# Windowed attention and two MLPs on one core: the layout and order of the q, k and v loads

## What was changed

Double 4 and double 5 are now loaded as they lie and turned on TensorE too, so that all of batch 0 goes that way; fill of double 4 stands in the head, fill of double 5 in the MLP's third step. From batch 1 on, q and k are loaded for a whole sequence of four heads at a time: a group is sixteen DMAs of 72 KB that serve three doubles, and there are six groups in place of twenty doubles' loads. VectorE turns the columns of the double out of the group's buffer, the 64 columns of k ahead of the double with them, so that ScalarE's copy of them is gone from batch 1 on. A third v buffer is added, and v is asked for a double sooner. The constants, the order of sync's issues and the waits change with it.

```diff
@@ -25,7 +25,7 @@
...
 DOUBLES = BATCH * COLS * PAIRS // 2
-QK_BUFS, V_BUFS = 3, 2
+QK_BUFS, V_BUFS = 3, 3
 RING = 3 * CHUNK
...
@@ -40,7 +40,8 @@
...
 BLOCK = 32
-BLOCKS_IN = 2 * 8 * 16
+GROUP_IN = 2 * 8 * 16
+BATCH_DOUBLES = 2 * COLS
 W_SLOTS = 3
...
@@ -141,13 +142,20 @@
...
         staged = place("staged", A_STAGED, [P, 4, CHUNK])
-        v_second = place("v_second", A_STAGED, [P, V_BUFS, UB, 4 * HD])
-
+        v_second = place("v_second", A_STAGED, [P, 2, UB, 4 * HD])
+
+
+        k_nat = att("k_nat", [UQ // QT, QK_BUFS, QT, 4 * HD])
         q_nat = att("q_nat", [UQ // QT, QK_BUFS, QT, 4 * HD])
-        k_nat = att("k_nat", [UQ // QT, QK_BUFS, QT, 4 * HD])
-        q_blocks = place("q_blocks", A_ATT, [P, QK_BUFS, QT * 4 * HD])
-        k_blocks = place("k_blocks", A_ATT + QK_BUFS * QT * 4 * HD * 4, [P, QK_BUFS, QT * 4 * HD])
-        v_nat = att("v_nat", [P, V_BUFS, UB, 4 * HD])
+        v_nat = att("v_nat", [P, 2, UB, 4 * HD])
+        nat = QT * 4 * HD * 4
+        v_third = place("v_third", A_ATT + (QK_BUFS + 1) * nat, [P, UB, 4 * HD])
+
+
+        far, seq = (A_WC - A_ATT - (QK_BUFS - 1) * nat) // 4, SEQ * 4
+        q_blocks = [place("q_blocks0", A_WC + seq, [P, 2, SEQ]), place("q_blocks1", A_WC + 5 * seq, [P, 2, SEQ])]
+        k_blocks = [place("k_blocks0", A_WC + 3 * seq, [P, 2, SEQ]),
+                    place("k_blocks1", A_ATT + (QK_BUFS - 1) * nat, [P, 2, far])]
         q_t = att("q_t", [P, 2, 2, UQ])
...
@@ -360,17 +368,20 @@
...
                 self.qk_buf, self.qk_arrived = n % QK_BUFS, QK_IN * (n // QK_BUFS + 1) - (2 * 16 if n % QK_BUFS == 0 else 0)
-                if n < V_BUFS or not early:
-                    self.v, self.v_in = v_nat[:, n % V_BUFS, :, :], v_in[n % V_BUFS]
-                    self.v_loads = n // V_BUFS + (n < V_BUFS)
+                if early and n >= 2:
+                    self.v, self.v_in, self.v_loads = v_second[:, n % 2, :, :], v_second_in[n % 2], 1
                 else:
-                    self.v, self.v_in, self.v_loads = v_second[:, n % V_BUFS, :, :], v_second_in[n % V_BUFS], 1
+                    buf = n % 2 if n < BATCH_DOUBLES else n % V_BUFS
+                    self.v, self.v_in = v_nat[:, buf, :, :] if buf < 2 else v_third[:, :, :], v_in[buf]
+                    self.v_loads = 1 + n // FIRST_DOUBLES if n < BATCH_DOUBLES else n // V_BUFS + (1 if buf < 2 else -1)
+                self.nat_buf = QK_BUFS - 1 - self.qk_buf
+                self.natural = n < BATCH_DOUBLES
+                self.group = n % 2
                 self.slot = n % 2
                 self.early = early
-                self.fill_bank = n % 2 * 2
-                self.late = n - FIRST_DOUBLES + 1
-                self.blocks_arrived = BLOCKS_IN * ((n - FIRST_DOUBLES) // QK_BUFS + 1)
-                self.halos = sum(i // 2 % COLS > 0 for i in range(n + 1))
+                self.fill_bank = n % 2 * 2 if early else 2 if n == FIRST_DOUBLES else ATT_BANK
+                self.late = n - BATCH_DOUBLES + 1
+                self.group_arrived = GROUP_IN * (n // BATCH_DOUBLES)
                 self.score_banks = (GATE_BANK, ATT_BANK, 0) if n == 0 else (GATE_BANK if early else ATT_BANK,) * UB
...
@@ -438,7 +449,7 @@
...
             up_dmas(pool, 1)
-            pool.wait_ge(turned, 6)
+            pool.wait_ge(filled, FIRST_DOUBLES + 1)
             out_dma(pool, 1)
...
@@ -482,44 +493,49 @@
...
                 rows = slice(start + t * n, start + (t + 1) * n)
-                eng.dma_start(k_nat[:, buf, t, :].rearrange("p (h d) -> p h d", d=HD),
+                eng.dma_start(k_nat[:, QK_BUFS - 1 - buf, t, :].rearrange("p (h d) -> p h d", d=HD),
                               k[b, heads, rows, :].rearrange("h p d -> p h d")).then_inc(
                                   first_in if i == 0 and t == 0 else qk_in[buf], 16)
-        def load_blocks(eng, to, source, i):
-
-            b, col, buf, head = i // 2 // COLS, i // 2 % COLS, i % QK_BUFS, i % 2 * 4
-            rows = slice(col * UQ, (col + 1) * UQ)
-            for r in range(2):
-                for j in range(2):
-                    at = slice((2 * r + j) * BLOCK, (2 * r + j + 1) * BLOCK)
-                    for p in range(2):
-                        eng.dma_start(
-                            to[at, buf, p * UQ:(p + 1) * UQ].rearrange("c (t d) -> c t d", d=BLOCK),
-                            source[b, head + 2 * p + r, rows, j * BLOCK:(j + 1) * BLOCK].rearrange(
-                                "(t c) d -> c t d", c=BLOCK)).then_inc(blocks_in[buf], 16)
-
         def load_qk(eng, i):
-            if i < FIRST_DOUBLES:
-                load_q(eng, i)
-                load_k(eng, i)
-                return
-            if i - QK_BUFS < FIRST_DOUBLES:
-                eng.wait_ge(filled, i - QK_BUFS + 1)
-            else:
-                eng.wait_ge(q_turned, i - QK_BUFS - FIRST_DOUBLES + 1)
-                eng.wait_ge(k_turned, i - QK_BUFS - FIRST_DOUBLES + 1)
-            load_blocks(eng, q_blocks, q, i)
-            load_blocks(eng, k_blocks, k, i)
+            load_q(eng, i)
+            load_k(eng, i)
+
+        def load_group(eng, b, group):
+
+            if b > 1:
+                last = BATCH_DOUBLES * (b - 1) + 2 * (COLS - 1) + group - BATCH_DOUBLES + 1
+                eng.wait_ge(q_turned, last)
+                eng.wait_ge(k_turned, last)
+            elif group == 1:
+                eng.wait_ge(filled, FIRST_DOUBLES)
+            for to, source in ((q_blocks[group], q), (k_blocks[group], k)):
+                for r in range(2):
+                    for j in range(2):
+                        at = slice((2 * r + j) * BLOCK, (2 * r + j + 1) * BLOCK)
+                        for p in range(2):
+                            eng.dma_start(
+                                to[at, p, 0:SEQ].rearrange("c (t d) -> c t d", d=BLOCK),
+                                source[b, 4 * group + 2 * p + r, :, j * BLOCK:(j + 1) * BLOCK].rearrange(
+                                    "(t c) d -> c t d", c=BLOCK)).then_inc(blocks_in[group], 16)
         def load_v(eng, i):
...
             d = Double(i, early=i < FIRST_DOUBLES)
-            if i >= FIRST_DOUBLES:
-
-                eng.wait_ge(mixed, i - V_BUFS + 1 if i >= FIRST_DOUBLES + V_BUFS else i - FIRST_DOUBLES + 1)
+            if i > BATCH_DOUBLES + 2:
+
+                eng.wait_ge(mixed, i - V_BUFS + 1)
+            elif i == BATCH_DOUBLES + 2:
+
+                eng.wait_ge(filled, BATCH_DOUBLES)
+            elif i >= BATCH_DOUBLES:
+
+                eng.wait_ge(mixed, i - 1)
+            elif i >= FIRST_DOUBLES:
+
+                eng.wait_ge(mixed, i - FIRST_DOUBLES + 1)
             for j in range(UB):
...
@@ -593,16 +610,20 @@
...
             load_qk(sp, 5)
-            sp.wait_ge(turned, 6)
+            sp.wait_ge(filled, FIRST_DOUBLES + 1)
+            load_v(sp, FIRST_DOUBLES)
+            load_group(sp, 1, 0)
             load_weights(0)
...
                     i = s // 2 + FIRST_DOUBLES
-                    if i < DOUBLES:
-                        load_v(sp, i)
-                    if i + 2 < DOUBLES:
-                        load_qk(sp, i + 2)
+                    if i + 1 < DOUBLES:
+                        load_v(sp, i + 1)
+                    if i == FIRST_DOUBLES:
+                        load_group(sp, 1, 1)
+                    elif i < DOUBLES - 2 and i % BATCH_DOUBLES >= BATCH_DOUBLES - 2 and i >= BATCH_DOUBLES:
+                        load_group(sp, i // BATCH_DOUBLES + 1, i % 2)
                 t = prep_at(s - 1)
...
@@ -635,7 +656,12 @@
...
                     pe.wait_ge(qk_in[d.qk_buf], d.qk_arrived)
-                if d.n >= 2:
+                if d.n == FIRST_DOUBLES:
+                    pe.wait_ge(unfilled, d.n)
+                    pe.wait_ge(k_copied, d.n)
+                elif not d.early:
+                    pe.wait_ge(turned_out, 2 * d.n)
+                elif d.n >= 2:
                     pe.wait_ge(unfilled, d.n - 1)
...
@@ -649,7 +675,7 @@
...
                         pe.transpose(ps[:, d.fill_bank, at], q_nat[:, d.qk_buf, t, heads], ident[0:n, 0:n])
-                        mm = pe.transpose(ps[:, d.fill_bank + 1, at], k_nat[:, d.qk_buf, t, heads], ident[0:n, 0:n])
+                        mm = pe.transpose(ps[:, d.fill_bank + 1, at], k_nat[:, d.nat_buf, t, heads], ident[0:n, 0:n])
                 mm.then_inc(filled, 1)
...
@@ -660,15 +686,16 @@
             def score(d):
-                if d.early:
+                if d.natural:
                     pe.wait_ge(unfilled, d.n + 1)
                     pe.wait_ge(k_copied, d.n + 1)
-                    if d.n >= 1:
-                        pe.wait_ge(maxed, 2 * d.n)
                 else:
...
                     pe.wait_ge(k_turned, d.late)
+                if not d.early:
                     pe.wait_ge(turned_out, 2 * d.n)
+                elif d.n >= 1:
+                    pe.wait_ge(maxed, 2 * d.n)
                 for i in range(UB):
...
@@ -785,6 +812,8 @@
...
```

(47 more changed lines are left out.)

## What the kernel has to compute

```python
scores = scale * np.matmul(q, k.transpose(0, 1, 3, 2))
rel = pos[:, None] - pos[None, :]
scores = np.where((rel >= 0) & (rel < 64), scores, -1000000000.0)
attn = softmax(scores)
x = np.matmul(attn, v)                         # to (2304, 512)
x = (sigmoid(x @ w_gate) * (x @ w_val)) @ w_out    # 512 -> 1536 -> 512
out = ((x @ w_a) * (x @ w_b)) @ w_out2             # 512 -> 1536 -> 512
```

## Where the time went without the edit

| what | before |
|---|---|
| median of 3 runs | 938.68 us (937.51 to 940.49) |
| the profiled execution's own time | 939.19 us |
| span of the profiled execution | 937.4 us |
| granted TensorE clock, mean | 0.995 |
| PE busy | 922.8 us (98%) |
| DVE, ACT, POOL busy | 629.3 us, 463.9 us, 182.7 us |
| chain that ended last | PE 91%, SP queue 6%, DMA 1% |
| sync's DMA queue, 13 to 115 us | 39592 packets, 53.3% of 16 engines' time |
| DMA share, 60 to 108 us | 0.95 |
| SP's blocked issues of q | 160, median 442 ns each |
| PE idle, 0 to 30 us and 108 to 111.8 us | 8.46 us and 3.26 us |

### One profiled run, no edit

How to read it: one execution, slowest core, us unless ns; L and a number is a source line. 1 busy time by engine, 2 the same in 40 slices (tenths; PEclk the granted TensorE clock), 3 DMA queues, 4 the chain that set the end, 5 groups by cost and what they waited for, 6 DMA issues and landing times.

```text
span 937.4 us, 17090 instructions
## 1 busy us (share of the span) xinstructions
PE 922.8 (98%) x6181; PEld 855.0 (91%) x6181; DVE 629.3 (67%) x1316; ACT 463.9 (49%) x924; POOL 182.7 (19%) x270
## 2 busy tenths in 40 slices
PE   8899899999999999999999999999999999999998
PEld 6899888888888888888999999999999999999998
DVE  7589588576757658646657475858676757564757
ACT  7577585576657647633444335425253424334232
POOL 4153333323134233334332000000000000000000
PEclk9899999999999999999999999999999999999999
DMA  8789879877788857936773486667796666966663
GB/s 189 196 254 264 247 212 280 246 210 218 232 238 254 226 145 238 304 111 246 254 276 124 146 337 247 238 247 266 283 359 226 247 241 247 328 250 260 224 248 135
DMA packets 181604, 222.40 MB, mean 237 GB/s; under 512 B 115216, under 2 KB 136208, under 8 KB 179216
## 3 DMA queue, kind: packets, MB, share of 16 engines
q1 hardware_dynamic: 164576, 170.43, 56.4%
q0 software_dynamic: 15200, 50.34, 16.4%
q10 hardware_dynamic: 1744, 0.52, 0.2%
HBM read 178.78 MB, written 42.47 MB: 236 GB/s over the span
## 4 chain that ended last, share of the span: by engine, by line
PE 91%; SPq 6%; DMA 1%; issue 0%; DVE 0%; POOL 0%; POOLq 0%
PE ps L721 15%; PE ps L722 14%; PE ps L860 14%; PE ps L858 14%; PE ps L723 14%; PE ps L859 14%; SPq L497 3%; PE ps L713 2%; SPq L546 2%; PE ps L676 2%; SPq L526 1%; PE ps L689 1%; DMA v_nat<-in_v 1%; DMA v_second<-in_v 1%; PE ps L659 0%
## 5 line engine op out<-in xcount | busy, mean ns | idle before, releaser
L721 PE MATMUL ps<-x_hi,gv_hi 128*128 128x512 f32 (+2 forms) x488 | 179.8, 368 | 0.8 <-DVE neg_max L1205 0.8
L723 PE MATMUL ps<-x_hi,gv_lo 128*128 128x512 f32 (+2 forms) x488 | 179.1, 367 | 0.0
L722 PE MATMUL ps<-x_lo,gv_hi 128*128 128x512 f32 (+2 forms) x488 | 179.0, 367 | 0.0
L858 PE MATMUL ps<-xc,wc 128*128 128x384 f32 x504 | 170.2, 338 | 0.0
L859 PE MATMUL ps<-xc,wc 128*128 128x384 f32 x504 | 170.2, 338 | 0.0
L860 PE MATMUL ps<-xc,wc 128*128 128x384 f32 x504 | 170.2, 338 | 0.0
L1390 DVE TENSOR_TENSOR tt<-ps,tt 128x384 f32<-128x384 f32 x108 | 59.1, 555 | 83.5 <-PE ps L860 83.1
L243 POOL DMA_DIRECT2D w_raw<-in_moe_w_gate x60 | 45.8, 764 | 317.6 <-DVE wo_lo L1283 312.0
L860 PE MATMUL ps<-wc,hc_lo 128*128 128x256 f32 x378 | 106.9, 283 | 0.0
L858 PE MATMUL ps<-wc,hc_hi 128*128 128x256 f32 x378 | 106.9, 283 | 0.0
L859 PE MATMUL ps<-wc,hc_hi 128*128 128x256 f32 x378 | 106.9, 283 | 0.0
(11 more groups left out here) (114 smaller groups left out, 1666.5 us busy)
## 6 DMA issues: line engine op xcount, KB each, us to landing
wc<-wprep SPq DMA_DIRECT2D x54, 1024.0 KB, 6.9
wc<-wprep SPq DMA_DIRECT2D x54, 768.0 KB, 5.7
wprep<-p_out SPq DMA_DIRECT2D x18, 1792.0 KB, 7.1
w_raw<-in_moe_w_gate POOLq DMA_DIRECT2D x60, 256.0 KB, 3.8
w_raw<-in_moe_w_val POOLq DMA_DIRECT2D x60, 256.0 KB, 4.3
w_raw<-in_moe_w_out POOLq DMA_DIRECT2D x60, 256.0 KB, 4.7
v_nat<-in_v SPq DMA_DIRECT2D x58, 128.0 KB, 6.4
xr<-x_dram SPq DMA_DIRECT2D x3, 1536.0 KB, 10.6
```

What stands on the lines that cost most here:

```text
L721: pe.matmul(dst, w_h, m_h, start=first, stop=False)
L722: pe.matmul(dst, w_h, m_l, start=False, stop=False)
L723: return pe.matmul(dst, w_l, m_h, start=False, stop=last)
L858: pe.matmul(dst, s_h, m_h, start=opens, stop=False, skip_group_check=True)
```

## Measured

Faster: a run takes 1.2% less time than it did.

The changed kernel takes 928.38 us (median of 4 executions, 927.89 to 928.42) where the kernel before took 939.59 us (937.51 to 942.11, 4 executions): a ratio of 0.9878, 95% interval 0.9852 to 0.9905, or 11.2 us less. The profiled execution took 928.4 us with a span of 926.5 us, 10.9 us shorter than before.

What follows compares the result with a forecast made beforehand. The prediction took TensorE to bound the kernel: 938.7 less 11.9 us for both stops and their slow clock, plus 1.8 us of transposes and 1 us of new stops, gave 929.6 us, range 926.0 to 936.0.

Steps and rivals of the forecast that it cites:

- the first stop: About 25 to 29 us into the span, TensorE waits 3.8 us for double 3's v; forecast to go.
- TensorE bounds, and stops twice for v, 3.8 and 3.3 us: TensorE busy 922.8 of 937.4 us; waits for double 3's v and, ending the first MLP chunk, double 9's.
- Each stop is paid again in clock, 3.3 and 1.5 us: Lower granted clock behind both stops: half clock until about 36.3 us costs 3.3 us, 0.64 over 4.2 us costs 1.5 us.
- With double 4 loaded as it lies, double 3's v is issued 5.8 us sooner: In sync's queue, four issues replace sixteen, so this v comes 5.8 us sooner, against 3.8 us late.
- The second v is asked a double sooner, and sync has little left to issue there: At the first MLP chunk's end, double 9's v is asked earlier, so the 3.3 us stop should go.
- Sixteen transposes cost at most 1.8 us, new stops 1 us: Added on TensorE: transposes at most 0.11 us each, 1.8 us together; 1 us allowed for small stops in the head.
- The burst of two large groups: Rival: two groups, about 12.7 us each, due by some 66 us, delay double 7 and weights: 942 us; chance of slower 0.07.

Runs made afterwards that it cites:

- a kernel whose profiled execution had a stop of 1.4 us: The changed kernel with double 3's v issued only after TensorE has turned double 2: 930.96 us, ratio to the kernel before 0.9921.
- order alone was changed: Kernel before with double 3's v ahead of double 4's q and k, later v a double sooner, VectorE's double 4 turn last in head: 934.85 against 939.13 us.

## Review

### Why the prediction was right, and where its reasons fell short

The measured outcome, 11.2 us less (ratio 0.9878), has two causes, two stops of TensorE that are gone, and each was shown by itself. The main one is the first stop: turning doubles 4 and 5 (a double is four heads of 192 positions) on TensorE, alone, brought the kernel from 941.06 to 931.59 us (ratio 0.9916, 0.9888 to 0.9944). The second is asking v a double sooner: alone it brought 939.13 to 934.69 us. The two together, with q and k of every later double still loaded in blocks of one double, sixteen issues each, and with the two v buffers, took 928.20 us, as the whole change does (928.38 us). The single gains, 9.5 and 4.4 us, add up to more than the 11.2 us: the kernel before had medians from 939.13 to 941.06 us in the different comparisons, and on top of the turn the sooner v was worth 931.59 - 928.20 = 3.4 us.

**TensorE bounds, and stops twice for v, 3.8 and 3.3 us.** Right: both waits are gone from the profile after, and idle time fell by 8.2 us in all. The forecast called the second one double 9's; it was double 8's, by the order of sync's v loads and of the mixes. Right ahead of that v, four loads of the second MLP's weights (4.3 us) stood behind the sixteen block issues, which the forecast did not name.

**Each stop is paid again in clock, 3.3 and 1.5 us.** Right for the kernel before: its mean clock was 0.995, after it is 1.000, and 0.005 of 937.4 us is 4.7 us. As a fixed price of a stop it is wrong. With the turn on TensorE alone the same 3.3 us stop stood at 105 us, the clock behind it was 1.00, and the kernel lost only the 3.2 us of the stop; other executions of that kernel reached 934.56 us at a mean clock of 0.996. The Trainium skill ("TensorE: Matmul & The Clock Gate", Part 1) says that the slow clock is the default state and that activity releases it, and that the number of matmuls which run slow at a kernel's start differs between runs of one kernel. The 0.50 behind the first stop agrees with the default state; that the outcome varies behind a stop in mid kernel as well is what the two outcomes behind the same 3.3 us show.

**With double 4 loaded as it lies, double 3's v is issued 5.8 us sooner, more than it was late, and the first stop goes.** Right about the queue: that v was issued at 16.63 us in place of 21.68, 5.1 us sooner, and the stop went. The reason was incomplete, for it left out VectorE, which in the kernel before waited 1.8 us for double 4's blocks, until 25.1 us, with low parts of weights that TensorE needs next behind them in its order. The v wait lay over this and hid about 1.1 us (an estimate, from low parts ready at 26.9 us and a mix that could have ended at 25.8 us). That both loads matter shows when the same v is put ahead of double 4's sixteen block issues and nothing else is changed: the kernel took 939.89 us against 939.13, because the blocks came 4.4 us later and TensorE stopped 5.7 us for those low parts. The change removes both waits at once. With double 4 turned on TensorE, VectorE only copies a finished bank and waits for no DMA. The forecast did not count this second wait, and it was in part luck that the change happened to remove it too. How much of the first stop's gain is due to v and how much to the blocks was not separated.

**The second v is asked a double sooner, and sync has little left to issue there.** The first half is enough by itself: asked sooner, with two buffers, the stop went, even with sixteen issues for each double still in the queue. The second half is neither needed nor refuted. Sync's queue made shorter by 24 issues, with v asked at its old step, left the stop at 3.3 us, because TensorE had gained as much as sync. The groups shorten it by more at that place, and with v at its old step they were not run.

**Sixteen transposes cost at most 1.8 us, new stops 1 us.** Both somewhat high: the transposes took 0.08 us each, 1.3 us, and the new waits came to 0.4 us while 1.5 us of old small waits in the head went. Together these two put the forecast 0.5 + 2.1 = 2.6 us too low in gain, and the 0.7 us not accounted for goes the other way: that is how 9.1 us were forecast where the spans differ by 10.9 us and the medians by 11.2 us.

**The burst of two large groups may hold double 7 back.** It did not: VectorE waited for no blocks after the change, though the DMA share was 0.98 from 36 to 60 us and 1.05 from 60 to 100 us. (The 8 and 5 us of this case added to 929.6 us make 942.6 us; 942 was written.) The groups also brought nothing beyond the sooner v. The Trainium skill ("DMA: Bandwidth & Descriptors", the section Bandwidth) calls transfers under 64 KB, measured there for loads that GpSimd issues, dominated by their descriptors, which would speak for DMAs of 72 KB over those of 24 KB. Here sync issues them, a packet is 128 bytes in both, and a packet of sync's queue took 22.9 ns on average without the groups and 22.4 ns with them (from 13 to 115 us: 40370 packets in 56.6% of 16 engines' time, and 42346 in 58.0%), so the larger DMAs were hardly cheaper to move. The times, 928.20 and 928.38 us, say little on this, since TensorE waits for no block in either kernel.

### What to carry to other kernels

A wait in the profile may lie over another that ends before it. Ask what each engine in the neighbourhood is itself waiting for at that moment (here VectorE's 1.8 us for blocks, just ahead of and under TensorE's 3.8 us for v), and whether the cure of the first makes the second longer. When a load comes late out of a long in-order queue, asking for it earlier was the cure here (4.4 us by itself); shortening the queue helps only if the consumer does not speed up by as much (here both gained about 6 us, and the stop stayed).

### What the runs showed of the hardware that was not expected

The lower clock behind a stop is not fixed by the length of the stop. 3.3 us of idle time was followed by a mean clock of 0.64 over 4.2 us in the kernel before and by 1.00 in the kernel with only the turn changed, and a kernel whose profiled execution had a stop of 1.4 us took 929.58 us at a clock of 1.000 there and 934.36 us at 0.996 in another execution.

The clock can also fall where TensorE never stops for long, and need not. Windows of the kernel before, and then the same stretches of the kernel in which order alone was changed (columns: from:to, length, busy us and instructions of PE, PEld, DVE, ACT and POOL, PE clock, DMA share, GB/s):

```profile
18.00:20.00 2.00, 1.23 (x28) 1.12 (x28) 1.93 (x18) 1.91 (x9) 1.48 (x3) 1.00 0.80 164
20.00:22.00 2.00, 1.33 (x12) 1.01 (x10) 1.86 (x8) 2.00 (x11) 0.69 (x2) 1.00 1.00 307
22.00:24.00 2.00, 2.00 (x36) 1.77 (x34) 1.32 (x3) 1.62 (x5) 1.88 (x3) 1.00 0.93 158
...
18.00:20.00 2.00, 1.23 (x28) 1.12 (x29) 1.93 (x18) 1.91 (x10) 1.91 (x3) 1.00 0.47 93
20.00:22.00 2.00, 1.33 (x10) 0.93 (x9) 1.86 (x8) 2.00 (x10) 0.80 (x2) 0.95 1.05 342
22.00:24.00 2.00, 2.00 (x28) 1.64 (x27) 1.20 (x3) 0.80 (x3) 1.77 (x3) 0.50 0.98 223
```

TensorE was busy 1.23 and 1.33 us of each 2 us in both, and its longest single wait there was 0.8 us in both. Behind it the clock was 1.00 in the kernel before and at the half level, 0.50, in the other. These runs do not show what decides it.

The spread of the times goes with it: without either v stop the executions of the changed kernel lie within 0.5 us (927.89 to 928.42 us), and with several small stops, in the kernel where order alone was changed, they went from 929.61 to 939.33 us.
